# Doubled columns written by VectorE, and operand splits and row maxima at other places in their engines' orders

**Profile.** The page is one execution under the profiler, slowest core; times in us unless marked ns, Lnnn a source line. Parts: engine busy times, 40 slices in busy tenths (PEclk is TensorE's granted clock), DMA queues, the critical chain, the costliest instruction groups (busy, mean ns, idle before and its releaser), DMA issues.

```text
span 484.1 us, 8980 instructions
## 1 busy us (share of the span) xinstructions
PE 467.7 (97%) x3053; PEld 449.8 (93%) x3053; DVE 325.5 (67%) x640; ACT 215.7 (45%) x546; POOL 237.5 (49%) x255
## 2 busy tenths in 40 slices
PE   7998899999999999999999999999999999999996
PEld 5887889998999999998999999998999999989996
DVE  7584885969887655669888464678889522237563
ACT  2451445354735424165644424145645322245552
POOL 6430566755657224446657325245666322235673
PEclk9998999999999999999999999999999999999999
DMA  7867436353434772223444493213453300005552
GB/s 117 175 130 167 131 100 183 99 162 88 118 96 119 122 152 69 68 70 89 117 105 128 102 159 93 68 26 104 120 121 94 108 22 0 1 20 121 132 123 100
DMA packets 83129, 49.82 MB, mean 103 GB/s; under 512 B 43508, under 2 KB 81932, under 8 KB 83084
## 3 DMA queue, kind: packets, MB, share of 16 engines
q1 hardware_dynamic: 82940, 49.08, 42.5%
q10 hardware_dynamic: 144, 0.16, 0.1%
HBM read 47.23 MB, written 2.00 MB: 102 GB/s over the span
## 4 chain that ended last, share of the span: by engine, by line
PE 76%; DVE 15%; issue 5%; POOL 2%; ACT 1%; DVEq 0%; ACTq 0%
PE bank L1130 37%; PE bank L1143 16%; PE bank L1146 8%; PE bank L1089 3%; PE bank L1077 3%; DVE u L869 2%; PE bank L1084 2%; PE bank L1025 2%; DVE xr L823 2%; PE bank L1100 2%; PE bank L1018 1%; DVE win L839 1%; POOL w L978 1%; DVE xn L830 1%; DVE x2T L864 1%
## 5 line engine op out<-in xcount | busy, mean ns | idle before, releaser
L986 POOL TENSOR_TENSOR hidT<-hid,hidT 128x384 fp32r<-128x384 f32 x112 | 117.9, 1053 | 198.5 <-ACT hidT L609 198.4
L609 ACT CAST hidT<-hid 128x384 fp32r<-128x384 f32 x112 | 57.6, 514 | 120.2 <-DVE hid L852 76.4
L1130 PE MATMUL bank<-x2T,win 128*128 128x384 f32 x512 | 100.0, 339 | 4.0 <-DVE win L839 2.5
L1130 PEld LDWEIGHTS bank<-x2T,win 128*128 128x128 f32 x512 | 87.4, 188 | 6.2 <-DVE win L839 3.8
L846 DVE SCALAR_TENSOR_TENSOR u<-th,bank 128x384 f32<-128x384 f32 x48 | 26.5, 553 | 77.1 <-ACT th L634 77.1
L1130 PE MATMUL bank<-xT,wg 128*128 128x384 f32 x384 | 76.2, 341 | 1.7 <-DVE u L846 1.6
L1130 PE MATMUL bank<-xT,wv 128*128 128x384 f32 x384 | 75.5, 339 | 0.6 <-DVE hid L852 0.6
L1130 PEld LDWEIGHTS bank<-xT,wg 128*128 128x128 f32 x384 | 66.6, 190 | 3.5 <-DVE u L846 2.1
L1130 PEld LDWEIGHTS bank<-xT,wv 128*128 128x128 f32 x384 | 66.7, 188 | 1.6 <-DVE hid L852 0.9
L1143 PE MATMUL bank<-w,hidT 128*128 128x320 f32 x360 | 63.6, 312 | 0.9 <-POOL w L978 0.6
L978 POOL TENSOR_TENSOR w<-shared,w 128x320 fp32r<-128x320 f32 x60 | 53.3, 889 | 11.6 <-ACT w L628 11.6
(11 more groups left out here) (138 smaller groups left out, 627.2 us busy)
## 6 DMA issues: line engine op xcount, KB each, us to landing
shared<-in_moe_w_out SPq DMA_DIRECT2D x38, 320.0 KB, 5.1
shared<-in_moe_w_in SPq DMA_DIRECT2D x34, 256.0 KB
dx<-m_rows SPq DMA_DIRECT2D x9, 512.0 KB, 4.0
shared<-in_moe_w_in SPq DMA_DIRECT2D x34, 128.0 KB
k_in<-in_k SPq DMA_DIRECT2D x12, 160.0 KB, 4.3
v_in<-in_v SPq DMA_DIRECT2D x12, 160.0 KB, 4.6
o_in<-in_o_gate SPq DMA_DIRECT2D x12, 160.0 KB, 4.4
shared<-in_moe_w_gate SPq DMA_DIRECT2D x6, 256.0 KB
```

The costliest lines, as they stand in the source:

```text
L609: a.copy(hidT[:, i % NH, 0], hid[:, i % 2]).then_inc(s_hid_hi, 1)
L986: gp.tensor_tensor(hidT[:, i % NH, 1], hid[:, i % 2], hidT[:, i % NH, 0].bitcast(F32), ALU.subtract).then_inc(s_hid_lo, 1)
L1130: last = te.matmul(dst, w[:, blk, col:col + P], x[:, part, xb, :], start=(n == 0), stop=(n == len(terms) - 1))
```

**Old kernel.**

- median of 3 runs: 484.65 us (484.3 to 486.71)
- the profiled execution: 485.95 us, span 484.1 us
- PE (TensorE) busy: 467.7 us, 97%
- DVE (VectorE) busy: 325.5 us, 67%
- POOL (GpSimd) busy: 237.5 us, 49%
- ACT (ScalarE) busy: 215.7 us, 45%
- granted TensorE clock: 0.995 of full speed
- GpSimd hid remainder, L986: x112, 1053 ns each
- VectorE win remainder, L839: x64, 666 ns each

**Reference program.**

```python
# q, k, v, o_gate: (2, 8, 768, 40); i_gate, f_gate: (2, 8, 768)
for t in range(768):                       # attention with exponential gates, per head
    m_new = max(f_t + m, i_t);  f_s = exp(f_t + m - m_new);  i_s = exp(i_t - m_new)
    C = f_s * C + i_s * outer(v_t, k_t);   n = f_s * n + i_s * k_t
    y_t = sigmoid(o_t) * (C @ q_t) / max(|n . q_t|, 1)
x = y as (1536, 320)
xn = x / sqrt(mean(x * x) + 1e-6) * rms_g
x2 = (silu(xn @ w_gate) * (xn @ w_val)) @ w_out              # 320 -> 1536 -> 320
h = x2 @ w_in;  out = (max(h, 0) + alpha * min(h, 0)) @ w_out2   # 320 -> 2048 -> 320
```

**Patch.** VectorE writes the last 64 columns of xn a second time itself, from the same inputs, where ScalarE copied them; the transposes wait for VectorE's semaphore. The first split of w_out2 of each tile (ScalarE's copy and GpSimd's subtraction) goes from behind the last val item to behind x2T. ScalarE's last split of w_out2 goes ahead of the rounding of the last hidden block. In the first merged tile the weights item whose piece is ("v", 2) goes from behind MLP item 4 (out1 0) to behind gate 2, in all engines; VectorE's share of that item is the subtraction for the piece before it, ("g", 2). The rows 1 and rows 2 items go behind val 2, ahead of the weights item there.

```diff
+_piece = ("weights", (PIECES.index(("v", 2)),))
+FIRST.remove(_piece)
+FIRST.insert(FIRST.index(("mlp", ("gate", 2))) + 1, _piece)
+for _part, _behind in ((2, ("val", 2)), (1, ("val", 2))):
+    FIRST.remove(("att", ("rows", _part)))
+    FIRST.insert(FIRST.index(("mlp", _behind)) + 1, ("att", ("rows", _part)))
...
@@ ScalarE @@
-                elif what == "scale":
-                    act.wait_ge(s_xn, BACK + n + 1)
-                    a.copy(xn[:, g, DM:DUP], xn[:, g, DM - REM:DM]).then_inc(s_xn_dup, 1)
...
                     if j == J1 - 1:
                         split_win(t, 0)
                         split_win(t, 1)
-                        split_w2(t, 0)
...
                         a.copy(x2T[:, 0, :, g * CH:(g + 1) * CH], tri(X2BANK[g])).then_inc(s_x2_hi, 1)
+                    split_w2(t, 0)
                 elif what == "in":
                     if j > 1:
                         split_w2(t, j - 1)
                     if j < J2 - 2:
                         split_win(t, j + 2)
-                    round_hidden(t, J1 + j)
                     if j == J2 - 1:
                         split_w2(t, J2 - 1)
+                    round_hidden(t, J1 + j)
@@ VectorE, scale @@
-                    vec.scalar_tensor_tensor(xn[:, g, 0:DM], xa[:, :, :].rearrange("p h d -> p (h d)"), stat[:, 2:3], grow[:, :], ALU.mult, ALU.mult).then_inc(s_xn, 1)
+                    own = xa[:, :, :].rearrange("p h d -> p (h d)")
+                    for into, cols in ((0, slice(0, DM)), (DM, slice(DM - REM, DM))):
+                        last = vec.scalar_tensor_tensor(xn[:, g, into:into + cols.stop - cols.start], own[:, cols], stat[:, 2:3], grow[:, cols], ALU.mult, ALU.mult)
+                    last.then_inc(s_xn, 1)
@@ GpSimd, mlp @@
-                if what == "val" and j == J1 - 1:
+                if what == "x2T":
                     split_w2(t, 0)
@@ TensorE, xT @@
-                    pe.wait_ge(s_xn_dup, n + 1)
+                    pe.wait_ge(s_xn, BACK + n + 1)
```

More of the change, by code:

```diff
@@ L307, in program @@
         s_xn = sem("s_xn")
-        s_xn_dup = sem("s_xn_dup")
         s_x_mm = sem("s_x_mm")
```

**Predicted.** TensorE, busy 97% of the span, was taken as the bound, so only its waits could give time: 0.45 + 0.6 + 0.13 + 0.55 + 0.2, about 1.9 us, giving 482.8 us, range 481.4 to 484.9.

**Outcome.** The edit cost 0.58% of the run time.

The changed kernel took 488.25 us (median of 10 runs, 486.64 to 490.88), the kernel before 485.63 us beside it (10 runs, 484.3 to 486.71). The ratio is 1.0058, 95% interval 1.0042 to 1.0074: slower by 0.42 to 0.74%, about 2.8 us. The profiled execution had a span of 486.3 us against 484.1.

A forecast was written before the change was run, and what follows sets the result against it.

The forecast's parts named there:

- The doubled columns: Normalised rows: ScalarE loses its duplicate copy's stop, three TensorE waits give 0.6 us together; VectorE's 64 extra columns fall in slack.
- The order of the first merged tile: First tile: TensorE's 1.59 us wait goes but it waits at the hidden product instead; earlier next u leaves 0.45 us.
- The end: After the last projection: split ahead of hid, subtraction about 1 us earlier, TensorE waited only 0.6 us, so 0.55 us back.
- The turn to the second block: First to second block: first w split moves behind the transposes, ScalarE's copy waited little, VectorE sets the pace; 0.2 us allowed.
- the strongest danger: In the turn: GpSimd's moved split stretches VectorE's chain 0.9 us in four tiles; with doubled writes 488.2 us; slower given 0.09.
- my two terms: The gains forecast at the end of the kernel, 0.55 us, and in the turn to the second block, 0.2 us.
- The opening: Kernel's opening: the hop from ScalarE to the transpose saves about 0.13 us.

**Why the prediction was wrong.**

The forecast was 482.8 us, a saving of 1.9 us with 0.09 for slower; the kernel became about 2.8 us slower (ratio 1.0058, interval 1.0042 to 1.0074).

The main cause is contention between VectorE and GpSimd. Work was moved onto VectorE, and to other moments of its list, where a GpSimd subtraction runs beside it. In the rows of these traces a VectorE instruction with its inputs in SBUF that began beside a running GpSimd subtraction ended only with or behind it: the addition of one column, 0.15 us alone, took 1.07 us and ended at 61.01 us with the GpSimd subtraction of 59.59 to 61.01. This acts in two places: the doubled write alone cost about 3.0 us and the new order alone about 2.1, in part by the clock that fell behind its wait, while the moved splits alone gave 1.1 back.

- **The doubled columns.** I wrote that ScalarE loses a stop with its copy of 64 columns, that three waits of 0.2 us go, and that VectorE's 64 columns are small and fall where it has slack. That step failed, and by the most. With this part alone the kernel was 0.61% slower (interval 0.39 to 0.82), about 3.0 us. In the last row group of each merged tile the two writes took about 2.1 us, one behind a GpSimd instruction and one behind the next, where one write had taken 1.31 us. The products behind them came late and TensorE's wait for GpSimd's remainder of the second output weights grew from 0.2 to 0.7 us, three times, which is 1.5 us of the 3.0. No run moved GpSimd there; that it stretched the writes is read from the times of the rows. With ScalarE keeping the copy in just those three groups of the twelve, the loss fell to 0.09% (interval -0.04 to 0.22). The row of 1.31 us for a write that takes 0.55 us elsewhere stood in front of me; I priced the addition by its columns.

- **The order of the first merged tile.** I said that the first wait would go and a second would grow by less, for a gain of 0.45 us, since VectorE's list keeps its length. (The 1.59 us that I gave for the first wait is the weight load's row; the products waited 1.33 us.) The first half held: the gate product u, which TensorE waits for, came at 55.83 us and not 57.16, and the hidden block with it. The 0.45 us were to come from an earlier next u; it came later, at 63.40 us and not 60.52. That is the step that failed here. But the hidden block is what releases GpSimd's string of three subtractions, 4 us long. Before, it ran mostly beside copies behind the next u; now it ran beside a scan, a column addition and a weight subtraction ahead of it, which took 1.25, 1.07 and 1.73 us instead of 0.47, 0.15 and 0.42. TensorE waited 3.1 us at one place instead of 1.3 and 0.6 at two. With this order alone the kernel was 0.44% slower (interval 0.22 to 0.65), about 2.1 us. With the changed kernel's two GpSimd weight subtractions moved elsewhere and VectorE's list untouched, the addition and the subtraction took 0.15 and 0.42 us (one scan still 1.24), TensorE waited 0.84 and 0.88 us, the clock stayed at 1.0, and the projections behind them ended at 65.83 us, where they had ended at 68.69 (65.98 before the change). That kernel was still 0.48% slower than the one before (interval 0.27 to 0.70), as it gave most of this back later, in a 1.6 us wait for GpSimd at about 80 us, so the proof is in the stretch and not in the total.

- **The clock, which had no term in my sum.** Behind the 3.1 us wait the granted clock was 0.57 from 64 to 68 us, near the level of 1.2 GHz, and two projections took 2.55 and 2.24 us instead of 1.64 and 1.67, some 1.5 us together. That is as large as the growth of the wait itself (3.1 less 1.9, or 1.2 us). The Trainium skill, TensorE: Matmul & The Clock Gate, in the part on the clock gate, says that the array runs at 1.2 GHz when idle and 2.4 GHz when busy; the granted clock of 0.57 behind the gap, 1.0 without it, agrees. With the order alone and spare products in the gap the ratio was still 1.0049, but its runs fall in two: four at clocks of 0.998 to 1.0 took 485.17 to 485.83 us, the kernel before at such clocks 484.79 to 485.68; six at 0.991 to 0.995 took 488.19 to 490.21 us. So that kernel's loss is nearly all in the runs with a low clock. How the 2.1 us of the order alone divide between wait and clock, and where the six runs lost their clock, stays open. The doubled write's loss is not clock: at 0.999 and 1.0 it took 487.59 and 487.72 us.

- **The end.** I said 0.55 us back, as ScalarE's last split no longer stands between hid and VectorE's subtraction. Right as to the wait: TensorE's 0.6 us are gone. The subtraction became shorter too, from 0.98 to 0.48 us, since it no longer meets a GpSimd instruction.

- **The turn to the second block.** I allowed 0.2 us and named as the strongest danger that GpSimd's moved split would stretch VectorE's chain there. It did not. The moves of splits alone made the kernel 0.23% faster (interval 0.06 to 0.41), about 1.1 us, near the 0.75 us of my two terms. The danger was real, in the wrong place. I had priced that case, with 0.15 us for each doubled write, at 488.2 us, and 488.25 was measured; that is luck, since the 3.6 us that I gave the turn did not come, and the doubled write cost about 3.0 us where I gave it 1.8.

- **The opening.** I said 0.13 us back from the shorter hop to the transpose. Not seen: the wait there went from 2.0 to 1.9 us, but the transpose itself started later, at 42.55 us instead of 42.17, as the two writes of an earlier group took 1.92 us where the one had taken 0.54.

The Trainium skill, SBUF — State Buffer, under "Who interferes with whom", says that a VectorE instruction with two SBUF inputs contends with a GpSimd instruction that reads SBUF, and that "Issue order, not op shape, decides who blocks." This trace agrees: the subtraction over 64 partitions from two SBUF tensors took 1.73 us beside GpSimd and 0.42 us without, while u and hid of the first block, with one input in PSUM, took 0.53 to 0.56 us in either case.

**What to carry to other kernels.**

Price a small addition to VectorE by what GpSimd does at that moment, not by its columns; a row of the same line that takes twice its shortest time is the sign to look for, and two short instructions there can meet two GpSimd instructions. When an item is pulled forward, follow what it releases on the other engines and what that then runs beside. A group of moves should be measured part by part: here one part gave 1.1 us and two took 2.1 and 3.0.

**What the runs showed of the hardware.**

- A VectorE addition of a single column on 8 partitions (0.15 us) took 1.07 us and ended at 61.01 us with the GpSimd instruction beside it. What set its length was where the other ended. A copy of 8x384 with a single input, in SBUF, was stretched too: 1.68 us beside GpSimd in the kernel before, 0.35 us in the changed kernel with GpSimd idle.
- GpSimd is held up in turn: its remainder of the second output weights, 0.88 us alone, took 1.23 us at 151.35 us of the changed kernel, where a VectorE subtraction ran from 151.31 to 151.87.
- Runs of one kernel differ by their mean granted clock: with spare products in the gap, 485.17 to 485.83 us at 0.998 to 1.0, and 488.19 to 490.21 us at 0.991 to 0.995. The changed kernel's ten runs lay at 0.990 to 0.996, the kernel before's at 0.995 to 1.0.
- Behind the same opening, with a wait of about 2 us of TensorE at 40 to 42 us, the clock from 42 to 48 us was 0.72 in the profiled execution of the kernel before and 1.0 in that of the kernel with the new order alone; the first gate projection took 2.41 and 1.55 us. So traces of two kernels can lie nearly 2 us apart before the change acts, and an event is best timed from its neighbours.
